# Seven block products in place of eight for three projections, with the ELU's maximum taken by VectorE over four blocks

**Profiler page.** The page is one execution under the profiler, slowest core; times in us unless marked ns, Lnnn a source line. Parts: engine busy times, 40 slices in busy tenths (PEclk is TensorE's granted clock), DMA queues, the critical chain, the costliest instruction groups (busy, mean ns, idle before and its releaser), DMA issues.

```text
span 1115.9 us, 18776 instructions
## 1 busy us (share of the span) xinstructions
PE 1099.6 (99%) x6560; PEld 1029.4 (92%) x6560; DVE 541.4 (49%) x1312; ACT 428.3 (38%) x1087; POOL 215.9 (19%) x361
## 2 busy tenths in 40 slices
PE   6999999999999999999999999999999999999998
PEld 5888888889999999999999999999999999999997
DVE  7888888896852212122122256553433334343333
ACT  5999999983212212112122121232323223232222
POOL 6677777784001001001010000000000000000000
PEclk9999999999999999999999999999999999999999
DMA  6455555566432002020020034300101010010000
GB/s 157 123 142 135 130 138 136 140 178 188 127 95 85 1 10 76 1 87 1 1 85 1 1 113 132 115 19 1 57 1 57 1 41 16 0 56 0 29 1 29
DMA packets 107741, 75.46 MB, mean 68 GB/s; under 512 B 60768, under 2 KB 93536, under 8 KB 107680
## 3 DMA queue, kind: packets, MB, share of 16 engines
q1 hardware_dynamic: 107680, 74.62, 23.6%
HBM read 55.65 MB, written 18.95 MB: 67 GB/s over the span
## 4 chain that ended last, share of the span: by engine, by line
PE 97%; DVE 1%; SPq 1%; issue 1%; ACT 0%; DMA 0%; POOL 0%; DVEq 0%
PE ps L1133 20%; PE ps L1135 19%; PE ps L1134 19%; PE ps L1205 18%; PE ps L1060 6%; PE ps L1044 5%; PE ps L998 3%; PE ps L1019 2%; PE ps L1020 2%; PE ps L1001 1%; PE ps L1021 1%; PE ps L1027 1%; PE ps L1028 1%; SPq L326 0%; PE ps L1029 0%
## 5 line engine op out<-in xcount | busy, mean ns | idle before, releaser
L1205 PE MATMUL ps<-weights,hid 128*128 128x512 f32 x864 | 213.5, 391 | 0.7 <-DVE hid L767 0.7
L1205 PEld LDWEIGHTS ps<-weights,hid 128*128 128x128 f32 x864 | 160.7, 188 | 28.9 <-DVE hid L767 1.1
L1133 PE MATMUL ps<-acts_odd,weights 128*128 128x384 f32 x480 | 161.6, 337 | 0.8 <-issue 0.8
L1134 PE MATMUL ps<-acts_odd,weights 128*128 128x384 f32 x480 | 161.5, 336 | 0.0
L1133 PE MATMUL ps<-acts,weights 128*128 128x384 f32 x480 | 161.0, 335 | 0.4 <-DVE acts L767 0.4
L1135 PE MATMUL ps<-acts_odd,weights 128*128 128x384 f32 x480 | 161.4, 336 | 0.0
L1135 PE MATMUL ps<-acts,weights 128*128 128x384 f32 x480 | 161.0, 335 | 0.0
L1134 PE MATMUL ps<-acts,weights 128*128 128x384 f32 x480 | 160.7, 335 | 0.0
L916 DVE TENSOR_TENSOR probs<-ps,probs 128x384 f32<-128x384 f32 x72 | 40.1, 557 | 245.4 <-PE ps L1135 245.4
L767 DVE TENSOR_TENSOR hid<-probs,hid 128x384 fp32r<-128x384 f32 x168 | 94.1, 560 | 97.5 <-ACT hid L727 55.7
L933 DVE TENSOR_SCALAR probs<-probs 128x384 f32<-128x384 f32 x96 | 34.5, 360 | 179.6 <-ACT probs L725 179.6
(11 more groups left out here) (88 smaller groups left out, 1864.7 us busy)
## 6 DMA issues: line engine op xcount, KB each, us to landing
late<-cum_scratch SPq DMA_DIRECT2D x32, 288.0 KB, 3.4
x_scratch<-late SPq DMA_DIRECT2D x64, 144.0 KB, 2.4
stage<-in_moe_w_out_dram SPq DMA_DIRECT2D x28, 256.0 KB, 3.4
xraw<-x_scratch SPq DMA_DIRECT2D x6, 768.0 KB, 5.4
y_scratch<-probs SPq DMA_DIRECT2D x6, 768.0 KB, 4.2
xraw<-y_scratch SPq DMA_DIRECT2D x6, 768.0 KB, 5.5
raw<-in_q_dram SPq DMA_DIRECT2D x32, 128.0 KB, 2.4
raw<-in_k_dram SPq DMA_DIRECT2D x32, 128.0 KB, 2.5
```

The lines of the kernel that those rows point to most:

```text
L1133: nc.tensor.matmul(o, w(0), x(0), start=start, stop=False)
L1134: nc.tensor.matmul(o, w(0), x(1), start=False, stop=False)
L1205: last = nc.tensor.matmul(o, hid[:, r, a, m * P:(m + 1) * P], weights[:, at:at + DM], start=u == 0 and a + w_lo == 0, stop=u == U2 - 1 and ...
```

**Timings so far.**

| | before |
|---|---|
| time, median of 3 (lowest to highest) | 1118.45 us (1118.42 to 1118.86) |
| span of the profiled execution | 1115.9 us |
| TensorE busy | 1099.6 us, 6,560 matmuls |
| VectorE busy | 541.4 us |
| ScalarE busy | 428.3 us |
| GpSimd busy | 215.9 us |
| share of TensorE in the chain that ended last | 97% |
| granted TensorE clock in the slices | 9 tenths or more throughout |

**Task.**

```python
# attention: q, k, v (4, 8, 576, 64), f (4, 8, 576), all float32
cum = np.cumsum(np.log(np.clip(f, 0.0001, 1.0)), axis=-1)
scores = scale * np.matmul(q, k.transpose(0, 1, 3, 2))
scores = np.where(causal, -1000000000.0, scores + cum[:, :, :, None] - cum[:, :, None, :])
attn = np.exp(scores - np.max(scores, axis=-1, keepdims=True))
attn = attn / (np.sum(attn, axis=-1, keepdims=True) + 1e-09)
x = np.matmul(attn, v).transpose(0, 2, 1, 3).reshape(2304, 512)
# gated layer: w_gate, w_val (512, 1536), w_out (1536, 512)
y = (1.0 / (1.0 + np.exp(-(x @ w_gate))) * (x @ w_val)) @ w_out
# ELU layer: w_in (512, 2048), w_out (2048, 512)
h = y @ w_in
g = np.where(h > 0.0, h, np.exp(np.minimum(h, 0.0)) - 1.0)
return g @ w2_out
```

**Patch.** A set is now a block of 768 tokens by 256 hidden columns by the whole depth of 512, in 2x2 blocks each way. Seven products of combinations of blocks, 6 matmuls of 384 columns each, take the place of eight (`products7`); two of them are accumulated onto others in PSUM. There are 36 sets in the gated phase (gate and value in turn) and 24 in the ELU phase. GpSimd and VectorE form the combinations of x, y and the weights ahead of the cut; ScalarE copies three products out of PSUM, and VectorE makes the four result blocks from six operations (`blocks`). In the ELU phase ScalarE takes the exponential over all four blocks at once (1,536 elements), and VectorE the minimum, the subtraction of one and the maximum over all four (`elu`). The up and down projections no longer alternate: all hidden values of a layer go to DRAM, are loaded again and are then cut for the down projection, whose matmuls stay as they were. The y between the layers stays in SBUF.

```diff
+        SETS1 = PR1 * NG * 2
+        SETS = SETS1 + PR2 * NG
+        N_OUT1 = 2 * PR1
+        N_IN2 = N_OUT1 + PR1
+        N_OUT2 = N_IN2 + PR2
+        N_ALL = N_OUT2 + PR2
+        def the_set(k):
+            if k < SETS1:
+                p, g, m = k // 6, k % 6 // 2, k % 2
+                return p, g, m, 2 * p + m
+            j, g = (k - SETS1) // NG, (k - SETS1) % NG
+            return j, g, None, N_IN2 + j
+        def last_set(n):
+            if n < N_OUT1:
+                return 6 * (n // 2) + 4 + n % 2
+            return SETS1 + NG * (n - N_IN2) + NG - 1
+        def long_bank(k, i):
+            return 2 * (k % 2) + (i == 1)
+        def ring_bank(k, i):
+            return 4 + (3 * k + (3, 2, 5).index(i)) % 4
+        ORDER = (4, 1, 3, 2, 5, 7, 6)
+        Y_BANKS = ((0, 1, 4, 5), (2, 3, 6, 7))
+        O_BANKS = ((0, 1, 4), (5, 6, 7))
...
+            def w_sums(n):
+                slot = n % 2
+                pool.wait_ge(s_w[slot], 16 * (n // 2) + 16)
+                if n > 0:
+                    pool.wait_ge(s_whi, n)
+                    pool.wait_ge(s_wlo, n)
+                a = wst[:, slot, :].rearrange("p (k f) -> p k f", k=NK)
+                nc.gpsimd.tensor_tensor(wt[:, 0:2].rearrange("p u c f -> p c u f"),
+                                        a[:, 0:2, :].rearrange("p c (u f) -> p c u f", u=2),
+                                        a[:, 2:4, :].rearrange("p c (u f) -> p c u f", u=2), ALU.add)
+                nc.gpsimd.tensor_tensor(wt[:, 2], a[:, 0:2, 0:P], a[:, 2:4, P:2 * P], ALU.add)
+                nc.gpsimd.tensor_tensor(wt[:, 3], a[:, 0:2, P:2 * P], a[:, 0:2, 0:P], ALU.subtract)
+                nc.gpsimd.tensor_tensor(wt[:, 4], a[:, 2:4, 0:P], a[:, 2:4, P:2 * P], ALU.subtract
+                                        ).then_inc(s_wsum, 1)
+            def x_sums(g, c):
+                pool.wait_ge(s_xadd, 2 * g + c + 1)
+                b, x_s = x_raw[c][:, 0], x_sum[c]
+                nc.gpsimd.tensor_tensor(x_s[:, 0:2], b[:, :, 0:T], b[:, :, T:GROUP], ALU.add).then_inc(s_xs, 1)
+                nc.gpsimd.tensor_tensor(x_s[:, 2], b[:, 0, 0:T], b[:, 1, T:GROUP], ALU.add)
+                nc.gpsimd.tensor_tensor(x_s[:, 3], b[:, 0, T:GROUP], b[:, 1, T:GROUP], ALU.subtract)
+                pool.wait_ge(s_xs, 2 * g + c + 1)
+                nc.gpsimd.tensor_tensor(b[:, 1, 0:T], b[:, 1, 0:T], b[:, 0, 0:T], ALU.subtract
+                                        ).then_inc(s_xsum, 1)
...
+            def copies(k):
+                for at, (i, bank, free) in enumerate(((0, long_bank(k, 4), 1), (1, long_bank(k, 1), 4),
+                                                      (2, ring_bank(k, 3), 3))):
+                    act.wait_ge(s_m, 7 * k + at + 1)
+                    if k > 0:
+                        act.wait_ge(s_c, 6 * k - 6 + free)
+                    elif i == 0:
+                        act.wait_ge(s_klo, NH)
+                        act.wait_ge(s_vlo, NH)
+                    nc.scalar.copy(cs3[:, i], ps[:, bank, 0:T]).then_inc(s_copy, 1)
...
+            y_out(NT - 1)
+            for k in range(SETS1, SETS):
+                j, g, m, n = the_set(k)
+                copies(k)
+                if k == SETS1:
+                    y_hi(2, 1)
+                    y_hi(2, 0)
+                if k == SETS1 + 1:
+                    w_hi(N_IN2 + 1)
+                if g == 2 and j + 2 < PR2:
+                    w_hi(N_IN2 + j + 2)
+                act.wait_ge(s_c, 6 * k + 6)
+                if k == SETS1:
+                    act.wait_ge(s_hlo, U1 * NT)
                 else:
-                    act.wait_ge(s_yst, 16 * NT)
-                for m in (0, 2):
-                    act.wait_ge(s_down2, TS * U2 * t + TS * (U2 - 1) + m + 1)
-                    nc.scalar.copy(oev[:, m], ps[:, Y_BANK + m, 0:DM]).then_inc(s_oea, 1)
-
-            run_tiles(act, elu_tile)
-
+                    act.wait_ge(s_g2, k - SETS1)
+                c = (c0, p3c)[k % 2]
+                nc.scalar.activation(p3e, c[:, :], ACT.Exp).then_inc(s_e, 1)
+                if k >= SETS - 2:
+                    w_hi(N_OUT2 + k - SETS + 2)
...
+            def y_lo(g, c):
+                dve.wait_ge(s_yhi, {(2, 1): 5, (2, 0): 6}.get((g, c), 2 * g + c + 1))
+                hi_part, d = (combos(yc[g], T)[:, l, :, c] for l in range(2))
+                cut_lo(d[:, 0:4], p3c if (g, c) == (2, 1) else ysum[:, :], hi_part[:, 0:4])
+                cut_lo(d[:, 4:6], yg[:, 2 + c].rearrange("p (i t) -> p i t", i=2), hi_part[:, 4:6])
+                cut_lo(d[:, 6], yg[:, c, 0:T], hi_part[:, 6]).then_inc(s_ylo, 1)
+            def blocks(k, c):
+                m1, m4 = ps[:, long_bank(k, 1), 0:T], ps[:, long_bank(k, 4), 0:T]
+                m2, m5 = ps[:, ring_bank(k, 2), 0:T], ps[:, ring_bank(k, 5), 0:T]
+                dve.wait_ge(s_m, 7 * k + 4)
+                dve.wait_ge(s_copy, 3 * k + 3)
+                nc.vector.tensor_tensor(c[:, 2], m2, cs3[:, 0], ALU.add).then_inc(s_c, 1)
+                nc.vector.tensor_tensor(c[:, 3], cs3[:, 2], m2, ALU.subtract).then_inc(s_c, 1)
+                dve.wait_ge(s_m, 7 * k + 5)
+                nc.vector.tensor_tensor(c[:, 1], m5, cs3[:, 2], ALU.add).then_inc(s_c, 1)
+                nc.vector.tensor_tensor(c[:, 0], cs3[:, 1], m5, ALU.subtract).then_inc(s_c, 1)
+                dve.wait_ge(s_m, 7 * k + 6)
+                dve.wait_ge(s_c, 6 * k + 4)
+                nc.vector.tensor_tensor(c[:, 0], m4, c[:, 0], ALU.add).then_inc(s_c, 1)
+                dve.wait_ge(s_m, 7 * k + 7)
+                nc.vector.tensor_tensor(c[:, 3], m1, c[:, 3], ALU.add).then_inc(s_c, 1)
...
+            def elu(k):
+                dve.wait_ge(s_e, k - SETS1 + 1)
+                c = (c0, p3c)[k % 2]
+                nc.vector.tensor_scalar(p3e, p3e, 1.0, -1.0, ALU.min, ALU.add).then_inc(s_em, 1)
+                dve.wait_ge(s_em, k - SETS1 + 1)
+                nc.vector.tensor_tensor(c[:, :], c[:, :], p3e[:, :], ALU.max).then_inc(s_g2, 1)
...
+                if k == 1:
+                    x_add(2, 0)
+                if k == 2:
+                    x_add(2, 1)
+                    x_lo(2, 0)
+                if k == 3:
+                    x_lo(2, 1)
...
+            y_sums()
+            for k in range(SETS1, SETS):
+                j, g, m, n = the_set(k)
+                if k > SETS1:
+                    elu(k - 1)
+                if k >= SETS1 + 2:
+                    dve.wait_ge(s_h2st[k % 2], 16 * ((k - SETS1) // 2))
+                if k == SETS1:
+                    dve.wait_ge(s_h, 4 * PR1 * NG)
+                if k == SETS1 + 1:
+                    dve.wait_ge(s_ylo, 2 * NG)
+                blocks(k, (c0, p3c)[k % 2])
+                if k == SETS1:
+                    y_lo(2, 1)
+                    y_lo(2, 0)
+                if k == SETS1 + 1:
+                    w_lo(N_IN2 + 1)
+                if g == 2 and j + 2 < PR2:
+                    w_lo(N_IN2 + j + 2)
+                if k >= SETS - 2:
+                    w_lo(N_OUT2 + k - SETS + 2)
+            elu(SETS - 1)
...
-                if isinstance(s, int) and s == NH:
-                    pe.wait_ge(s_max, 5 * NH)
-                    val(0, 0, 0)
                 if within(s, 1, NH):
                     products(s - 1, c + 3, 0)
-                if isinstance(s, int) and s == NH - 1:
-                    pe.wait_ge(s_max, 5 * NH - 1)
-                    gate(0, 0, 0)
-                if isinstance(s, int) and s == NH + 1:
-                    gate(0, 0, 1)
-                    pe.wait_ge(s_ptlo, 5 * NH)
-                    val(0, 0, 1)
...
-            def up(o, where, u, part, b):
-
-                for kk in range(NK):
-                    last = three(o, lambda lo: w_cols(where, u, lo, part, kk),
-                                 lambda lo: (xh, xl)[lo][b][:, kk, :], kk == 0, kk == NK - 1)
-                return last
-
...
+            def products7(k):
+                p, g, m, n = the_set(k)
+                w = combos(wc[:, w_slot(n)], P)
+                x = combos((xc if k < SETS1 else yc)[g], T)
+                pe.wait_ge(s_wlo, n + 1)
+                if k < SETS1:
+                    pe.wait_ge(s_xlo, 2 * g + 2)
+                else:
+                    pe.wait_ge(s_ylo, 2 * g + 2)
+                for i in ORDER:
+                    bank = ring_bank(k, i) if i in (2, 3, 5) else long_bank(k, 1 if i in (1, 6) else 4)
+                    if i == 4:
+                        if k >= 2:
+                            pe.wait_ge(s_c, 6 * k - 7)
+                        if k in (SETS1, SETS1 + 1):
+                            pe.wait_ge(s_yea, 2 * NT - 2 if k == SETS1 else 2 * NT)
+                            pe.wait_ge(s_yed, 2 * NT - 2 if k == SETS1 else 2 * NT)
+                    if i == 5 and k == 0:
                         pe.wait_ge(s_o, 2 * NH)
-                    else:
-                        pe.wait_ge(s_yea, 2 * t)
-                        pe.wait_ge(s_yed, 2 * t)
```

(238 more changed lines are left out.)

731 lines of the change are left out of this document (377 added, 354 removed).

**Forecast.** The prediction took TensorE to bound the kernel where the change acts. Its sum was 1118.5 - 62.5 (matmuls) + 30 (ELU phase) + 8 (third x group) + 9 (attention) + 5 (reloads) = 1108 us, range 1088 to 1130.

**Effect.** Run time went up by 4.8%.

The changed kernel takes 1171.59 us (median of 4, 1171.34 to 1173.04) against 1118.43 us before. The ratio is 1.048, with a 95% interval of 1.0465 to 1.0495, so it is 53 us slower. The forecast was 1108 us, with a range of 1088 to 1130.

What follows compares the result with a forecast made beforehand.

Steps and rivals of the forecast that it cites:

- Saving of 62.5 us by 360 fewer matmuls of 0.1735 us: Three up projections: matmuls fall from 2,880 to 2,520, so 360 x 0.1735 = 62.5 us leave TensorE's path.
- ELU phase 30 us: Whole ELU phase: VectorE's serial order, last y group's cut, weight cuts and the end add some 30 us.
- ELU bound by VectorE: ELU sets: VectorE takes 7.8 us, perhaps 7.6, against TensorE's 7.3; over 24 sets this costs 8 to 10 us.
- the y group: Start of the ELU phase: cutting the last y group ahead of the first ELU set costs about 12 us.
- weight cuts: ELU phase: cutting weights costs 4 us.
- The wait at the end: End of the ELU phase: the down projection needs the last maximum, about 7 us.
- The ELU of 8.6 us a set: Strongest way to end slower: VectorE's ELU order takes 8.6 us, phase stalls by 55 us, time 1133 us; slower had 0.24.
- Attention 9 us: Attention, ScalarE and VectorE already busy: combinations cut there, and gate products no longer filling its drain, cost 9 us.
- Third x group 8 us: Third x group: waits for GpSimd's sums, ten at 1.11 us per 384 columns, and cuts behind them, cost 8 us.
- Reloads and output weights 5 us: The two reloads of hidden values and output weights cost 5 us.

**Why the prediction was wrong.**

The main cause of the outcome: the new work of VectorE, GpSimd and ScalarE mostly falls where TensorE has to wait for it, at the joins of the stages. It is the making and cutting of the combinations for the seven products, and the reloading and cutting of hidden values and output weights. The joins and the lower TensorE clock behind their waits gave back 116 us against the 62.5 us that the 360 fewer matmuls saved. The largest piece is attention's tail, its last steps, where the first combinations of x and of the weights are made. With that preparation moved behind attention, attention ended 33.3 us earlier (266.1 instead of 299.4 us), and TensorE waited 33.6 us behind it. In part that piece is VectorE held by GpSimd: with GpSimd's sums for the first x group (768 tokens) cut to a column, attention ended 14.9 us earlier and the kernel took 1159.4 instead of 1171.6 us.

Step by step:

- **Saving of 62.5 us by 360 fewer matmuls of 0.1735 us.** Right. The count fell by 360 and the undisturbed gated sets ran at 0.173 us a matmul.
- **ELU phase 30 us.** Near in its sum, 26.4 us, but in part by luck, since its parts missed in both directions. The single operations were sized well. The minimum-and-add took 0.96 us (forecast 1.1), the maximum 1.76 us when alone (1.85), the exp 1.49 us (1.5). Six block operations start 0.47 us apart, so they take 3.1 us and not 3.35. A set that cuts no weights is therefore hidden:

```profile
866.41 0.54 DVE L1092 TENSOR_TENSOR c<-ps,cs 128x384 f32<-128x384 f32 x1
...
871.02 0.96 DVE L1122 TENSOR_SCALAR xs<-xs 128x1536 f32<-128x1536 f32 x1 [1.55 <-ACT xs L963]
872.02 1.76 DVE L1124 TENSOR_TENSOR c<-c,xs 128x1536 f32<-128x1536 f32 x1
873.70 0.55 DVE L1092 TENSOR_TENSOR xs<-ps,cs 128x384 f32<-128x384 f32 x1
```

  This VectorE timeline of the changed kernel shows one set from block operation to block operation, 873.70 - 866.41 = 7.29 us, just TensorE's 42 x 0.1735. So the 8 to 10 us that the forecast gave to an ELU bound by VectorE were not there. By the starts of the sets' first matmuls, the first five sets, with the cut of the last y group and of weights, cost 7.8 us (forecast 12 for the y group). Each of four later sets that cut weights cost 1.4 us, and two more sets 0.4 and 1.0 us: some 7 us where the forecast had 4 for weight cuts. The wait at the end, ahead of the down projection, was 11.3 us instead of 7. The forecast's own parts add up to 31 to 33 us. Six of the 24 maxima, beside GpSimd's weight sums, took 2.7 us and the others 1.76. The ELU of 8.6 us a set, which the forecast named as the way to 1133 us, did not come.
- **Attention 9 us**, for cutting combinations in it and for the gate products that no longer fill its drain, the last steps in which no new head starts. This is the term that failed most: 38.7 us. The forecast named ScalarE as busy for 147 and VectorE for 139 of 160 us, and put 9 us without a working. It saw neither that one operation can be held for many times its length nor that the next maximum stands behind it in the same queue. A sum of 1,536 elements took 7.93 us where 1.75 us was its length alone, and a 2-element one 6.67 us. The matmuls missing from the drain cost 5.4 us: that much was left over when the preparation was moved behind attention.
- **Third x group 8 us**, for waiting until GpSimd's sums and the cuts of the third 768 tokens are done. Also too small: the gated phase lost 25.5 us, 21.7 of them in the set ahead of this group's first. The sums on GpSimd were seen. Not seen was what stands behind them: ScalarE waited 8.21 us for these sums, its copies of products came after them in its queue, and TensorE waited 5.55 us for the copies. Nor was the DMA queue: the fifth weight load waited for a late cut, the first store of hidden values stood behind it, and VectorE waited 6.17 us for that store. With the store issued first TensorE's wait fell from 13.85 to 7.60 us and the kernel to 1162.0 us.
- **Reloads and output weights 5 us.** Too small: 22.3 us in the first down projection and 8.2 us in the second. In the first, TensorE waited 5.4 us once and 9.2 us in three more waits (2.4, 3.7 and 3.1), each ended by a cut of VectorE. The last two of them lie right behind its cuts of the combinations of y. The rest, 7.7 us, goes with matmuls at the lower clock (0.95 on average from 580 to 760 us). This part was read from the trace and not tried in a run.
- **The clock, not in the sum at all.** TensorE's waits explain only part of the 116 us: its idle time grew by 90.2 us (from 16.3 to 106.5). Its busy time should have fallen from 1099.6 to 1037.1 us with the 62.5 us saved, and was 1062.7. The difference, 26 us, is an estimate of what slower matmuls cost, as busy time is modelled. The granted clock was 0.957 over the run (0.998 before). After each long wait the matmuls of 384 columns are listed at 0.66 to 0.69 us instead of 0.34, the lower of the two levels, 1.2 and 2.4 GHz. From 200 to 360 us the mean grant was 0.80 to 0.81. The Trainium skill, "TensorE: Matmul & The Clock Gate", Part 1, has the clock at 1.2 GHz after idleness and 2.4 GHz once the engine is busy; this trace agrees. No run changed the clock alone.

On the hold of VectorE, the Trainium skill, "SBUF — State Buffer", section "Who interferes with whom", states that a VectorE instruction with two SBUF inputs contends with a GpSimd instruction that reads SBUF, and that the shared pair of ports is an exclusive lock. The runs agree: operations with two SBUF operands were stretched to 3.47, 7.93 and 6.67 us, while the block operations, with one operand in PSUM, kept 0.53 to 0.56 us throughout, GpSimd busy or not. How long a hold lasts is read from the runs: the 6.67 us span seven GpSimd operations and not one.

What stays open is how the 33.3 us of attention's tail divide into VectorE held and VectorE, ScalarE and GpSimd simply given more to do. GpSimd's sums for the first x group left out gave 12 us; all sums of x made on VectorE instead gave only 4.3 us. So both seem to count, and the runs don't separate them further. Of the 116 us, attention's tail and the store's place in the queue were tried in runs; the waits at the two down projections and in the ELU phase are read from the trace alone.

**What to carry to other kernels.**

A change that takes matmuls away and adds vector work should be priced at the joins first: list for each first matmul of a stage the chain of loads, sums and cuts ahead of it, and count it in full unless a trace shows free time on every engine of the chain. An engine's idle share in a pipelined stage is no room for a long operation with a time-critical one behind it. An operation of VectorE with two SBUF operands can take as long as the run of GpSimd operations beside it, as the 6.67 us for 2 elements show. A store that frees a buffer should not be queued behind a load that waits for the engine that needs the buffer.

**What the runs showed of the hardware.**

VectorE's operation of 128x2 elements with both operands in SBUF took 6.67 us while GpSimd ran seven operations back to back. Its record ends in the last of the seven, not at the first boundary between two GpSimd operations. The reverse is seen too: the pair of GpSimd casts at the end of VectorE's sum of 1,536 elements took 2.37 us, and 0.87 us at the end of the one of 2 elements. Matmuls of 512 columns kept their spacing whether they ran alone (100 / 443 = 0.226 us) or alternated with those of 384 (0.228 us).
